# First pair's q and k in two parts, its third score group in another bank, and GpSimd's operations for the seven products paced

## What was changed

- The first 256 columns of the first pair's k and q are loaded, rounded and split on their own, before the rest; the first two score groups use only these.
- The first pair's score group 2 lies in banks 7 and 5 and waits for no scaled tile; its group 3 (banks 0 and 1) waits for two tiles. Orders of the first pair's work on all engines follow: the first phi and its norm come later on VectorE, GpSimd makes pair 1's k remainder before it multiplies by z, and the transposes of phi come after those of turn 2.
- GpSimd's sums of weights come before its mixes, and each of its 8 mixes and 14 remainders now waits for the rounding of one further hidden tile (steps 51 to 72). ScalarE's roundings of these operands begin five steps later, those of the weights (w2_hi) and their remainders 28 steps earlier.
- Six hidden tiles in place of three are read back ahead of the second projection's end of feeding.
- Layer two's output weights are staged in eight slots in y1 in place of four in the g tiles' memory; the last two chunks are split after the seven products; the remainders of the first g tiles come earlier in VectorE's order.

```diff
@@ -30,12 +30,17 @@
 PROB_AT = [sum(QPAD if a is None else P * (t + 1) for a, t in TILES[:i]) for i in range(NT + 1)]
 
 BANK5 = [0, 1, 2, 6, 7, 0, 1, 2]
+
+BANK6 = [0, 1, 2, 6, 7, 5, 0, 1]
 BANK3 = [0, 1, 2, 0, 1, 2, 1, 0]
 TAIL5_AT = 6 * 512 + 224
 TAIL3_AT = 512 + 224
 HALF_S = S // 2
 
 FREED5 = [-3, -2, -1, 0, 0, 1, 2, 3, 5]
+
+FREED6 = [-9, -9, -9, -9, -9, -9, 1, 2, 5]
+FREED56 = [-2, -1, -1, 0, 0, 1, 2, 3, 5]
 FREED3 = [-1, 0, 0, 1, 2, 3, 5, 4, 7]
 
 TURNS = [[(0, 0), (1, 0), (2, 0), (2, 1)], [(4, 0), (3, 0), (3, 1), (4, 1)], [(4, 2), (5, 0), (5, 1), (5, 2)],
@@ -49,7 +54,7 @@
 USES = []
 for _p in range(PAIRS):
     for _g in range(6):
-        if _p == 0 and _g == 2:
+        if _p == 0 and _g == 3:
             USES += [("phi", 0), ("tail", 0)]
         USES.append((_g, _p))
     if _p + 1 < PAIRS:
@@ -84,6 +89,8 @@
 
 
 HALF_F = FT // 2
+
+AHEAD = 2 * P
 UNITS = HALF_F * ((BLOCKS - 1) // 2)
 QUAD = 2 * P
 USED = 7
@@ -242,6 +249,11 @@
             s_gate = sem("s_gate")
             s_q = [sem(f"s_q{i}") for i in range(2)]
             s_k = [sem(f"s_k{i}") for i in range(2)]
+            s_kahead = sem("s_kahead")
+            s_qahead = sem("s_qahead")
+            s_ahead_hi = sem("s_ahead_hi")
+            s_ahead_klo = sem("s_ahead_klo")
+            s_ahead_qlo = sem("s_ahead_qlo")
             s_qn = sem("s_qn")
             s_z = sem("s_z")
             s_vm = [sem(f"s_vm{i}") for i in range(2)]
@@ -273,7 +285,7 @@
                 return TAIL5_AT if wide(p) else TAIL3_AT
 
             def bank(p, i):
-                return (BANK5 if wide(p) else BANK3)[i]
+                return (BANK6 if p == 0 else BANK5 if wide(p) else BANK3)[i]
 
             def score(p, i):
                 if i == NT - 1:
@@ -326,9 +338,11 @@
                     after(sp, s_wlo, f - 1)
                     sp.dma_start(w_in_stage[:, f % 2, :], w1_in[:, f, :]).then_inc(s_wstage[f % 2], 16)
 
-                load_k(0)
-                load_q(0)
+                sp.dma_start(k_raw[0][:, 0:AHEAD], kT_in[0, :, 0:AHEAD]).then_inc(s_kahead, 16)
+                sp.dma_start(q_raw[0][:, 0:AHEAD], qT_in[0, :, 0:AHEAD]).then_inc(s_qahead, 16)
                 sp.dma_start(beta_in[:, 0:H], beta.partition_broadcast(P)).then_inc(s_beta, 16)
+                sp.dma_start(k_raw[0][:, AHEAD:S], kT_in[0, :, AHEAD:S]).then_inc(s_k[0], 16)
+                sp.dma_start(q_raw[0][:, AHEAD:QPAD], qT_in[0, :, AHEAD:QPAD]).then_inc(s_q[0], 16)
                 load_q_nat(0)
                 load_z(0)
                 load_k(1)
@@ -418,10 +432,7 @@
                     pool.tensor_scalar(k, k, 1.0 / D ** 0.5, 1.0, ALU.mult, ALU.mult).then_inc(s_ks, 1)
 
                 def rest_of_k(p):
-                    if p > 0:
-                        pool.wait_ge(s_ks, p)
-                    else:
-                        pool.wait_ge(s_khi, 1)
+                    pool.wait_ge(s_ks, p)
                     after(pool, s_score, NT * (p - 1))
                     pool.tensor_tensor(k_lo[p % 2][:], k_raw[p % 2][:], k_hi[p % 2][:].bitcast(F32), ALU.subtract)\
                         .then_inc(s_klo, 1)
@@ -439,14 +450,19 @@
                     pool.tensor_tensor(wa_lo[:, f, :], w_in_stage[:, f % 2, :], wa_hi[:, f, :].bitcast(F32),
                                        ALU.subtract).then_inc(s_wlo, 1)
 
-                rest_of_k(0)
+                pool.wait_ge(s_ahead_hi, 1)
+                pool.tensor_tensor(k_lo[0][:, 0:AHEAD], k_raw[0][:, 0:AHEAD], k_hi[0][:, 0:AHEAD].bitcast(F32),
+                                   ALU.subtract).then_inc(s_ahead_klo, 1)
+                pool.wait_ge(s_khi, 1)
+                pool.tensor_tensor(k_lo[0][:, AHEAD:S], k_raw[0][:, AHEAD:S], k_hi[0][:, AHEAD:S].bitcast(F32),
+                                   ALU.subtract).then_inc(s_klo, 1)
                 negatives(0)
-                times_z(0)
                 scale_k(1)
                 rest_of_k(1)
+                times_z(0)
+                rest_of_q(1)
                 times_norm(0)
                 negatives(1)
-                rest_of_q(1)
                 for p in range(PAIRS):
                     first, last = chunks(p)
                     early = last if p >= HP else min(first + 1, last)
@@ -476,13 +492,12 @@
                 def round_q(p):
                     act.wait_ge(s_q[p % 2], 16 * (p // 2 + 1))
                     after(act, s_score, NT * (p - 1))
-                    act.activation(q_hi[p % 2][:], q_raw[p % 2][:], ACT.Copy, scale=1.0 if p else 1.0 / D ** 0.5)\
-                        .then_inc(s_qhi, 1)
+                    act.activation(q_hi[p % 2][:], q_raw[p % 2][:], ACT.Copy).then_inc(s_qhi, 1)
 
                 def round_k(p):
                     act.wait_ge(s_k[p % 2], 16 * (p // 2 + 1))
                     after(act, s_score, NT * (p - 1))
-                    act.activation(k_hi[p % 2][:], k_raw[p % 2][:], ACT.Copy, scale=1.0 / D ** 0.5 if p else 1.0)\
+                    act.activation(k_hi[p % 2][:], k_raw[p % 2][:], ACT.Copy, scale=1.0 / D ** 0.5)\
                         .then_inc(s_khi, 1)
 
                 def exps(p, i):
@@ -534,10 +549,18 @@
                     if 4 * (p - 4) + n >= 0:
                         copy_h(act, 4 * (p - 4) + n)
 
-                round_k(0)
-                round_q(0)
+                act.wait_ge(s_kahead, 16)
+                act.activation(k_hi[0][:, 0:AHEAD], k_raw[0][:, 0:AHEAD], ACT.Copy).then_inc(s_ahead_hi, 1)
+                act.wait_ge(s_qahead, 16)
+                act.activation(q_hi[0][:, 0:AHEAD], q_raw[0][:, 0:AHEAD], ACT.Copy, scale=1.0 / D ** 0.5)\
+                    .then_inc(s_ahead_hi, 1)
                 act.wait_ge(s_beta, 16)
                 act.activation(beta_exp[:, 0:H], beta_in[:, 0:H], ACT.Exp, scale=-1.0).then_inc(s_gate, 1)
+                act.wait_ge(s_k[0], 16)
+                act.activation(k_hi[0][:, AHEAD:S], k_raw[0][:, AHEAD:S], ACT.Copy).then_inc(s_khi, 1)
+                act.wait_ge(s_q[0], 16)
+                act.activation(q_hi[0][:, AHEAD:QPAD], q_raw[0][:, AHEAD:QPAD], ACT.Copy, scale=1.0 / D ** 0.5)\
+                    .then_inc(s_qhi, 1)
                 act.wait_ge(s_zero, 1)
                 exps(0, 0)
                 exps(0, 1)
@@ -572,11 +595,11 @@
                         exps(p, 6)
                         exps(p, 7)
                         prT_out(p, 1)
+                        prT_out(p, 2)
                         if p == 0:
                             phi_out(0)
                             tails_out(-1)
                             exp_neg(1)
-                        prT_out(p, 2)
                         exps(p, 8)
                         prT_out(p, 3)
                         if wide(p + 1):
@@ -629,10 +652,11 @@
                         dve.tensor_copy(rest2[rows, 0:HP], rest[rows, a:H:2]).then_inc(s_gate, 1)
                     dve.wait_ge(s_gate, 6)
 
-                def rest_of_first_q():
-                    dve.wait_ge(s_qhi, 1)
-                    dve.scalar_tensor_tensor(q_lo[0][:], q_raw[0][:], 1.0 / D ** 0.5, q_hi[0][:].bitcast(F32),
-                                             ALU.mult, ALU.subtract).then_inc(s_qlo, 1)
+                def rest_of_first_q(first, last, hi, hi_count, lo):
+                    dve.wait_ge(hi, hi_count)
+                    dve.scalar_tensor_tensor(q_lo[0][:, first:last], q_raw[0][:, first:last], 1.0 / D ** 0.5,
+                                             q_hi[0][:, first:last].bitcast(F32),
+                                             ALU.mult, ALU.subtract).then_inc(lo, 1)
 
                 def make_first_phi():
                     dve.wait_ge(s_expneg, 1)
@@ -690,19 +714,17 @@
                     step(p, 2 * g)
                     step(p, 2 * g + 1)
 
-                rest_of_first_q()
+                rest_of_first_q(0, AHEAD, s_ahead_hi, 2, s_ahead_qlo)
                 make_gate()
+                rest_of_first_q(AHEAD, QPAD, s_qhi, 1, s_qlo)
                 both(0, 0, lows)
                 both(0, 1, lows)
                 invert(0, 0)
                 both(0, 0, normalise)
+                both(0, 2, lows)
+                invert(0, 1)
+                both(0, 1, normalise)
                 make_first_phi()
-                lows(0, 4)
-                invert(0, 1)
-                normalise(0, 2)
-                lows(0, 5)
-                normalise(0, 3)
-                make_norm(0)
                 for p in range(PAIRS):
                     ahead = live(p + 1)
                     if wide(p):
@@ -710,7 +732,10 @@
                         if p > 0:
                             rest_of_x(p - 1, 1)
                         invert(p, 2)
-                        both(p, 2, normalise)
+                        normalise(p, 4)
+                        if p == 0:
+                            make_norm(0)
+                        normalise(p, 5)
                         invert(p, 3)
                         normalise(p, 6)
                         lows(p, 8)
```

(62 more changed lines are left out.)

## What the kernel has to compute

```python
# B, H, S, D = 4, 8, 576, 64
scores = q @ k.T / sqrt(D), causal; a = softmax(scores); local = a @ v
phi(x) = where(x > 0, x, exp(x) - 1) + 1
mem = (phi(q) @ M_prev) / (phi(q) . z_prev + 1e-6)
g = sigmoid(beta)[head]; x = g * mem + (1 - g) * local          # (2304, 512) tokens
h = x @ w_in;  g = where(h >= 1, h, where(h <= -1, 0, (h + 1)**2 / 4));  x = g @ w_out
h = x @ w2_in; g = max(h, 0) + alpha * min(h, 0);                y = g @ w2_out
```

## Baseline

| | |
|---|---|
| median of 3 runs | 1008.65 us (1007.9 to 1008.81) |
| profiled execution, its own time | 1008.84 us |
| span of its profile | 1007.0 us |
| TensorE busy | 975.0 us, 97% |
| VectorE / ScalarE / GpSimd busy | 60% / 46% / 35% |
| TensorE idle in 0 to 40 us / 40 to 80 us | 15.3 / 5.8 us |
| TensorE idle in 400 to 440 us | 1.65 us |
| gap of the chain of waits at 432.41 us, "issue" | 0.87 us |
| TensorE's waits in 720 to 1007 us, near 813 us | 1.0 us for ScalarE's g_hi, 0.7 us "issue" |
| granted TensorE clock | 1.00 throughout |

### Profiler output for the unedited kernel

One profiled execution on the slowest core, in us unless ns is written; L12 is line 12 of the kernel. 1 busy time (PEld: TensorE's weight loads), 2 busy tenths in 40 slices (PEclk: granted clock), 3 DMA queues, 4 the chain that ended last, 5 costly groups with the idle time before them and its releaser, 6 DMA issues.

```text
span 1007.0 us, 14976 instructions
## 1 busy us (share of the span) xinstructions
PE 975.0 (97%) x5328; PEld 782.7 (78%) x5328; DVE 605.6 (60%) x1163; ACT 465.9 (46%) x970; POOL 348.2 (35%) x314
## 2 busy tenths in 40 slices
PE   5889999999999999999999999999999999999998
PEld 3557777777777788978987778888888778888886
DVE  5886555555555400165768985455577776666655
ACT  5886666566566522355644663433233222232223
POOL 5886554334333047000005431866465400000000
PEclk9999999999999999999999999999999999999999
DMA  4344343333321156442532332344457553434423
GB/s 158 117 155 131 124 138 111 115 112 99 99 87 60 52 161 198 134 126 60 151 105 74 89 90 73 113 152 152 165 194 239 190 158 94 141 100 136 136 63 105
DMA packets 74185, 124.73 MB, mean 124 GB/s; under 512 B 8320, under 2 KB 20608, under 8 KB 74112
## 3 DMA queue, kind: packets, MB, share of 16 engines
q1 hardware_dynamic: 74112, 123.78, 39.0%
HBM read 81.28 MB, written 42.47 MB: 123 GB/s over the span
## 4 chain that ended last, share of the span: by engine, by line
PE 85%; POOL 5%; DVE 4%; issue 3%; ACT 2%; DMA 1%; SPq 0%; ACTq 0%; POOLq 0%
PE psum L189 20%; PE psum L1452 19%; PE psum L1464 15%; PE psum L1449 14%; PE psum L789 3%; PE psum L801 3%; DVE part L1051 2%; PE psum L1521 2%; PE psum L850 2%; PE psum L843 2%; PE psum L833 1%; PE psum L779 1%; PE psum L793 1%; ACT part L1057 1%; POOL wa_lo L439 1%
## 5 line engine op out<-in xcount | busy, mean ns | idle before, releaser
L1087 ACT ACTIVATE g_hi<-h_first 128x512 fp32r<-128x512 f32 (+1 forms) x108 | 63.6, 589 | 138.8 <-PE psum L1452 89.1
L189 PE MATMUL psum<-x_lo,wa_hi 128*128 128x512 f32 (+1 forms) x320 | 124.9, 390 | 0.0
L1449 PE MATMUL psum<-g_hi,wb_hi 128*128 128x512 f32 (+1 forms) x320 | 119.3, 373 | 4.4 <-DVE g_lo L1092 2.1
L189 PE MATMUL psum<-x_hi,wa_hi 128*128 128x512 f32 (+1 forms) x320 | 122.0, 381 | 0.8 <-ACT stage L161 0.6
L189 PE MATMUL psum<-x_hi,wa_lo 128*128 128x512 f32 (+1 forms) x320 | 122.2, 382 | 0.0
L1449 PE MATMUL psum<-g_hi,wb_lo 128*128 128x512 f32 (+1 forms) x320 | 118.0, 369 | 0.0
L1449 PE MATMUL psum<-g_lo,wb_hi 128*128 128x512 f32 (+1 forms) x320 | 117.8, 368 | 0.0
L1092 DVE TENSOR_TENSOR g_lo<-h_first,g_hi 128x512 fp32r<-128x512 f32 (+1 forms) x108 | 73.7, 683 | 68.9 <-ACT g_hi L1087 68.7
L1452 PE MATMUL psum<-wa_hi,g_hi 128*128 128x512 f32 x288 | 112.2, 390 | 1.7 <-ACT g_hi L1087 1.0
L1452 PE MATMUL psum<-wa_hi,g_lo 128*128 128x512 f32 x288 | 112.1, 389 | 0.0
L1452 PE MATMUL psum<-wa_lo,g_hi 128*128 128x512 f32 x288 | 112.0, 389 | 0.0
(11 more groups left out here) (177 smaller groups left out, 2112.4 us busy)
## 6 DMA issues: line engine op xcount, KB each, us to landing
spill<-stage SPq DMA_DIRECT2D x128, 256.0 KB, 2.0
h_first<-spill SPq DMA_DIRECT2D x88, 256.0 KB, 2.6
h_more<-spill SPq DMA_DIRECT2D x40, 256.0 KB, 2.6
q_raw<-in_qT SPq DMA_DIRECT2D x16, 320.0 KB, 3.4
q_nat<-in_q_nat SPq DMA_DIRECT2D x16, 320.0 KB, 3.3
v_nat<-in_v_nat SPq DMA_DIRECT2D x16, 320.0 KB, 3.2
k_raw<-in_kT SPq DMA_DIRECT2D x16, 288.0 KB, 3.1
w_in_stage<-in_w_in SPq DMA_DIRECT2D x16, 256.0 KB, 2.8
```

What stands on the lines that cost most here:

```text
L189: mm = pe.matmul(hid1(n), w[:, f, c * P:c * P + P], x[:, c, at:at + t], start=step == 0, stop=step == STEPS - 1)
L1087: act.activation(g_hi[:, n % G_RING, 0:t], h_in(n, t), ACT.Copy).then_inc(s_ghi, 1)
L1449: mm = pe.matmul(psum[:, 4 * (k % 2) + m, 0:t], w[:, f, cols], g, start=f == 0 and i == 0, stop=f == FT - 1 and i == 2)
```

## Forecast, written ahead of the run

TensorE, busy 97% of the span, was taken as the bound, with time won only where it waits or its supply falls short. Terms 2.5 + 5.7 + 1.2 + 0.5 = 9.9 us took 1008.65 to 998.8 us, range 995.8 to 1003.0.

## On the chip

The edit saved 1.3% of the run time.

The changed kernel takes 995.16 us (median of 4 runs, 995.13 to 995.4) beside 1008.73 us (4 runs): the ratio is 0.9867 with a 95% interval of 0.985 to 0.9884, a gain of 13.6 us. The profiled execution took 995.4 us with a span of 993.6 us, 13.4 us less than before. The forecast was 998.8 us with 995.8 as its lower end: the direction was right, the size was too small and the range missed by 0.6 us.

The account below looks back on a forecast made before the run.

Parts of the forecast that it names:

- GpSimd's new arrangement beside layer one's second projection: Middle of layer one's second projection: pacing GpSimd to one operation a step takes back 5.7 of 6.4 us lost.
- The pace of an undisturbed step: Layer one's second projection: the last 144 matmuls, 32.92 us over 12 steps, give 2.74 us a step of twelve.
- a lag of VectorE: Layer one's second projection: VectorE lags 0.1 to 0.2 us a step over 22 steps, 2 to 4 us, nearly absorbed.
- the earlier loads of the hidden tiles: Gap of 0.87 us at 432 us: loading hidden tiles earlier may take 0.5 us of it.
- Layer two: Waits near 813 us: weights and activations no longer behind the last weight splits, so 1.2 of 1.7 us goes.
- Opening: First pair: 256-column pieces and earlier loads give 1.5 us; with third group and tail's score, 2.5 us in all.
- The feared outcome: Layer one's second projection: paced operations stretch two VectorE operations a step, 22 steps lose 23 us, 1017 us; slower 0.02.

## Review

### Why the prediction had the direction and not the size

**The main cause of the outcome is GpSimd's new arrangement beside layer one's second projection: 7.1 of the 13.4 us.** The prediction said that GpSimd's operations had made VectorE too slow to feed TensorE there, that 6.4 us were lost, and that 5.7 would come back. The mechanism was right, and the term too small. With the old arrangement of the mixes put back alone, the kernel took 1002.53 us in place of 995.16, and the projection 204.31 us in place of 197.17. The two waits that tie each GpSimd operation to one step are 2.8 us of it (998.0 us without them). The other 4.3 us come with the order around them: the remainders' roundings start five steps later, and the weights' sums and splits have left the last steps. No kernel had only one of these two, but the traces put the 4.3 us on the later roundings: without the waits, they leave a pause in which VectorE wins back 4.4 us of lead. Beside a GpSimd operation VectorE's two-input maximum took 1.60 to 1.77 us for 0.69, and the one-input clip 1.51 us for 0.42. Where a remainder started 0.04 us ahead of GpSimd it kept its 0.69 us and GpSimd's operation took 1.80; where GpSimd started 0.06 us ahead, it took 1.30 and the remainder 1.79. The Trainium skill (SBUF — State Buffer, Who interferes with whom) says that a VectorE instruction with two SBUF inputs contends with a GpSimd instruction that reads SBUF, that one in a two-port mode contends with GpSimd too, and that the one that issues first holds the shared ports while the other blocks. These traces agree in the order and the durations; which mode the clip runs in, none of them shows.

**That term was mis-sized twice.** The pace of an undisturbed step was read as 2.74 us from the last 144 matmuls before the change, but that piece began with a restart after a gap. The undisturbed step is 2.72 us. So the 240 slow matmuls lost 61.25 - 54.4 = 6.85 us and the last 144 another 0.28, and the loss was 7.1 and not 6.4 us. And 0.7 us was held back for a lag of VectorE that would not be absorbed; TensorE never waited. One blocked operation per step makes 0.69 + 1.60 + 0.42 us, which just fit into 2.72 us. Only where the last six GpSimd operations come in pairs does VectorE fall up to 1.35 us behind, and the tiles made ahead absorb all of it.

**The step that failed most is the earlier loads of the hidden tiles: forecast 0.5 us, found 2.45 between the traces.** The prediction looked at one gap, 0.87 us long at 432 us, and gave the earlier loads 0.5 us of it. It put at nothing what the late tiles held up ahead of it, in the first projection's matmuls (the feed). A squaring on ScalarE waited for a tile, the copy that frees TensorE's bank stood behind it, and TensorE waited 0.64 us at 412 us and stopped again briefly at 413.5 us. So 1.30 us were lost ahead of the second projection, and 1.15 in its first steps. With only three tiles read ahead, in the old place, the kernel took 996.58 us, 1.4 us more, with two gaps of 0.38 and 0.30 us in the feed, which cost 1.18 us there. The gap of 0.87 us did not come back. In the kernel before, a load had landed later there, and the cause of that, and so of the 1.15 us, is open.

**Layer two: forecast 1.2 us, found 2.2, and mostly by another cause than named.** The prediction laid the waits near 813 us to the last weight splits. There are two, 0.75 us at 803 us and 0.96 us at 812 us. With VectorE's order alone put back, and the splits left in their new place, the kernel took 996.9 us, 1.7 us more: the first hidden tiles' slopes and remainders had stood behind sums of the seven products, for one of which VectorE itself waited 1.42 us. The second gap came back whole and the first with 0.26 us. What is left, about 0.5 us, fits the splits that were named. And the two gaps of the kernel before, 1.7 us long by the profile, cost 2.24 us.

**Opening: forecast 2.5 us, found 1.6 between the traces and about 2.1 by putting it back.** The first score came 1.7 us earlier (4.95 for 6.64) and the first pair's tail score 3.6 us earlier, as or beyond what was expected. With the first pair put back alone, the two runs with a full granted clock took 997.2 and 997.3 us, 2.1 more; two others, at 0.997 of it, took 999.4 and 999.5. What follows the first pair did not keep the rest. ScalarE's exponential and relu for the second pair's phi end at 22.0 us, and GpSimd makes phi and its product with z from there (22.12 us for 23.96 before, only 1.84 earlier, 1.54 us each), and VectorE waits 1.31 us for it before it scales the second pair's tiles. TensorE too was slow there, its value matmuls taking 2.83 us for 1.52. With one of its gaps filled by twenty matmuls that nothing reads, they took 1.51 us and the kernel stayed at 995.36 us. A new wait of 2.39 us for VectorE followed, and after it TensorE ran slowly again and VectorE waited 1.05 us for TensorE. So filling that gap wins nothing, and how the two engines share the rest of the opening's shortfall is open.

Sum: 1.6 + 2.45 + 7.14 + 2.24 = 13.4 us against 2.5 + 0.5 + 5.7 + 1.2 = 9.9. Three terms were too small and one too large, and what missed the range is their sum. The feared outcome, that each paced operation would stretch two of VectorE's, did not occur: each stretches one, in pairs at the end.

### What to carry to other kernels

Where two engines block each other, their work has to fit into one step of the engine that both feed: spread over the steps, one operation in each, the same 22 operations cost TensorE nothing, in the old arrangement 7.1 us. Look for the loss ahead of the gap too, since a load that comes late on one engine holds up whatever stands behind its wait in that engine's order. And take the undisturbed pace from a stretch without gaps, and measure a gap from start to start of the matmuls around it, since the profile counts idle time from ends that lie behind the next possible start.

### What the runs showed of the hardware

- A gap of TensorE cost about 0.27 us beyond the idle time that the profile gives it. Before, two gaps of 0.75 and 0.96 us made the stage 2.24 us longer; with VectorE's order put back, 0.26 and 0.96 us made it 1.77 us longer. Most of this is in the counting: matmuls of 512 columns start 0.23 us apart and are given 0.39 us each, so the idle time begins 0.16 us late. The rest is a slow first matmul, 0.47 us for 0.39, with 0.31 us to the next start (803.22 and 803.53 us), at a granted clock of 1.00.
- Two operations of VectorE and GpSimd that are released together block in the order of their start: 0.04 us of lead left a remainder at 0.69 us with GpSimd at 1.80, and 0.06 us the other way left GpSimd at 1.30 us with the remainder at 1.79.
- The granted clock reads 1.00 all through the opening, yet twelve value matmuls took 2.83 us at 24 us and 1.51 in the run with the filled gap. In that run, after a wait of 2.39 us, the clock fell in the records too, to 0.60 of 2.4 GHz on average in 30 to 33 us, a mix of its levels of 1.2 and 2.4 GHz, and two score matmuls of 512 columns took 0.80 us, where they took 0.50 in the changed kernel at 31.45 us. The opening's slow matmuls have these durations (0.79 us for the like pair at 9.47 us). The Trainium skill (TensorE: Matmul & The Clock Gate, Part 1: The HAM clock gate) says that the half rate is the default and that activity releases it; the durations agree, the column of the granted clock in the opening does not show it.
- Loads of 256 KB into the same tiles took 4.7 us from issue to landing in the kernel before and 2.8 us in the changed one with three tiles read ahead (medians of three and of four loads), in the same stretch; those into the neighbouring tiles took 5.1 and 4.4 us.
